# Main scores and tail scores placed elsewhere among the transposed units of an attention kernel

## The diff under test

The units T_M30 and T_M21 change places in the ring. On PE, the main scores of the next pair come right behind the corner, ahead of M30; M21 follows; the tail scores are made in two halves, one behind M21 and one behind M31, ahead of the tail transposes. ScalarE takes exponential 3 ahead of emptying the tail, and empties the row unit ahead of exponential 5. VectorE writes X ahead of emptying M1, and takes maxima 0 to 4 ahead of emptying M21. The ninth maximum gets a wait for the tail's transposes.

```diff
@@ -129,7 +129,7 @@
 
 
         TURNS = 10
-        T_M0, T_M1, T_M20, T_M21, T_M30, T_M31, T_TAIL, T_REST, T_PHI, T_ROW = range(TURNS)
+        T_M0, T_M1, T_M20, T_M30, T_M21, T_M31, T_TAIL, T_REST, T_PHI, T_ROW = range(TURNS)
         BY_ACT = [T_M0, T_M20, T_M30, T_TAIL, T_REST, T_PHI, T_ROW]
         BY_DVE = [T_M1, T_M21, T_M31]
 
@@ -466,21 +466,21 @@
                 empty_main(p, T_M30, 3, 0)
                 if more:
                     exps(p + 1, 2)
+                    exps(p + 1, 3)
                 else:
                     split_x(0, 0, 0)
                     split_x(0, 0, 1)
                 empty_tail(p)
-                if more:
-                    exps(p + 1, 3)
-                else:
+                if not more:
                     split_x(0, 0, 2)
                     split_x(0, 0, 3)
                 empty_rest(p)
                 empty_phi(p)
                 if more:
                     exps(p + 1, 4)
+                empty_row(p)
+                if more:
                     exps(p + 1, 5)
-                empty_row(p)
                 if more:
                     exps(p + 1, 6)
                     exps(p + 1, 7)
@@ -587,6 +587,8 @@
                 if m < FULL:
                     over, dst = mask[:, D + MAIN + P - n:], prob[:, e, tri(m) * P:tri(m) * P + n]
                 else:
+                    if p:
+                        dve.wait_ge(t_full, TURNS * (p - 1) + T_TAIL + 1)
                     over, dst = mask[:, 0:S], ptail[:, D:]
                 nc.vector.tensor_tensor_reduce(out=dst, in0=src, in1=over, scale=-SCALE, scalar=BIG, op0=ALU.add,
                                                op1=ALU.min, accum_out=negmax[:, p % 2, c:c + 1]).then_inc(s_read, 1)
@@ -666,23 +668,22 @@
             dve.wait_ge(made, 12)
             for p in range(NPAIR):
                 more, more2 = p + 1 < NPAIR, p + 2 < NPAIR
-                empty_second(p)
                 if p:
                     to_x(p - 1)
+                empty_second(p)
                 rows(p, 0)
                 rows(p, 1)
                 if more:
-                    maximum(p + 1, 0)
-                    maximum(p + 1, 1)
-                empty_main(p, T_M21, 2, 1)
+                    for c in range(4):
+                        maximum(p + 1, c)
                 rows(p, 2)
                 rows(p, 3)
                 if more:
-                    maximum(p + 1, 2)
-                    maximum(p + 1, 3)
+                    maximum(p + 1, 4)
+                empty_main(p, T_M21, 2, 1)
                 empty_main(p, T_M31, 3, 1)
                 if more:
-                    for c in range(4, 8):
+                    for c in range(5, 8):
                         maximum(p + 1, c)
                 if more2:
                     low_k(p + 2)
@@ -773,21 +774,25 @@
                         pe.wait_ge(s_read, NB * p)
                 if s == 3:
                     pe.wait_ge(x_free, p)
-                if s < FULL:
-                    for part, (a, b_) in enumerate(three_of):
-                        for e in range(2):
-                            r = slice(e * D, e * D + D)
-                            at, n = score_at(s, e)
-                            last = nc.tensor.matmul(flat[:, at:at + n], a[r, s * P:(s + 1) * P], b_[r, D:D + n],
-                                                    start=(part == 0), stop=(part == 2), skip_group_check=True)
-                else:
+                for part, (a, b_) in enumerate(three_of):
+                    for e in range(2):
+                        r = slice(e * D, e * D + D)
+                        at, n = score_at(s, e)
+                        last = nc.tensor.matmul(flat[:, at:at + n], a[r, s * P:(s + 1) * P], b_[r, D:D + n],
+                                                start=(part == 0), stop=(part == 2), skip_group_check=True)
+                if s:
+                    last.then_inc(s_full, 1)
+
+            def score_tail(p, half):
+                i = p % 2
+                if half == 0:
                     pe.wait_ge(s_read, NB * p + 4)
-                    at, n = score_at(s, 0)
-                    for c0, c1 in ((0, HALF), (HALF, S)):
-                        for part, (a, b_) in enumerate(three_of):
-                            last = nc.tensor.matmul(flat[:, at + c0:at + c1], a[:, MAIN:], b_[:, c0:c1],
-                                                    start=(part == 0), stop=(part == 2))
-                if s:
+                at, _n = score_at(FULL, 0)
+                c = slice(half * HALF, (half + 1) * HALF)
+                for part, (a, b_) in enumerate(((qlo[i], khi[i]), (qhi[i], klo[i]), (qhi[i], khi[i]))):
+                    last = nc.tensor.matmul(flat[:, at + c.start:at + c.stop], a[:, MAIN:], b_[:, c],
+                                            start=(part == 0), stop=(part == 2))
+                if half == 1:
                     last.then_inc(s_full, 1)
 
             def room(p, u):
@@ -878,22 +883,26 @@
                 last.then_inc(values_done, 1)
 
             pe.wait_ge(made, 12)
-            for s in range(FULL + 1):
+            for s in range(FULL):
                 score(0, s)
+            score_tail(0, 0)
+            score_tail(0, 1)
             for p in range(NPAIR):
                 more = p + 1 < NPAIR
                 turn_both(p, T_M0, 0)
                 turn_both(p, T_M1, 1)
                 turn_corner(p)
-                turn_one(p, T_M21, 2, 1)
                 if more:
                     for s in range(FULL):
                         score(p + 1, s)
                 turn_one(p, T_M30, 3, 0)
+                turn_one(p, T_M21, 2, 1)
+                if more:
+                    score_tail(p + 1, 0)
                 turn_one(p, T_M31, 3, 1)
+                if more:
+                    score_tail(p + 1, 1)
                 turn_tail(p)
-                if more:
-                    score(p + 1, 4)
                 turn_rest(p)
                 turn_phi(p)
                 turn_row(p)
```

## What the kernel has to compute

```python
# q, k, v: (4, 8, 576, 64) float32
scores = scale * q @ k.T                    # causal mask, 576 x 576 for each of 32 heads
a = exp(scores - scores.max(-1)); a /= a.sum(-1) + 1e-9
local = a @ v
q_p = where(q > 0, q, exp(q) - 1) + 1
mem_out = (q_p @ M_prev) / (q_p @ z_prev + 1e-6)
g = sigmoid(beta)
x = g * mem_out + (1 - g) * local           # as (2304 tokens, 512)
x = gate1(x @ w_in) @ w_out                 # 512 -> 2048 -> 512; 0 below -1, (h+1)^2/4, h above 1
out = silu(x @ w_in2) @ w_out2              # 512 -> 2048 -> 512
```

## Where the time went without the edit

| what | value |
|---|---|
| time, median of 3 runs | 1030.61 us (1030.39 to 1030.94) |
| profiled execution, its own time | 1031.17 us |
| its span | 1029.4 us |
| PE busy | 1004.5 us, 98% |
| VectorE (DVE) busy | 488.0 us, 47% |
| ScalarE (ACT) busy | 413.8 us, 40% |
| GpSimd (POOL) busy | 273.8 us, 27% |
| stretch 100 to 150 us: PE, DVE, ACT, POOL busy | 48.63, 44.37, 39.19, 45.76 us |

### Its profile

How to read it: one execution, slowest core, us unless ns; L and a number is a source line. 1 busy time by engine, 2 the same in 40 slices (tenths; PEclk the granted TensorE clock), 3 DMA queues, 4 the chain that set the end, 5 groups by cost and what they waited for, 6 DMA issues and landing times.

```text
span 1029.4 us, 16413 instructions
## 1 busy us (share of the span) xinstructions
PE 1004.5 (98%) x6256; PEld 921.8 (90%) x6256; DVE 488.0 (47%) x1063; ACT 413.8 (40%) x935; POOL 273.8 (27%) x276
## 2 busy tenths in 40 slices
PE   4999999999999999999999999999999999999998
PEld 3777777779999999999999999999999999999997
DVE  5888888855444354443444443323223233232322
ACT  4777777753233233332333554323222222232222
POOL 6899999878400000000000565000000000000000
PEclk8999999999999999999999999999999999999999
DMA  5455555412200000000000342000000000000000
GB/s 170 141 150 148 148 147 147 123 52 83 62 1 1 1 0 0 0 0 0 1 1 1 103 124 72 1 8 24 1 31 0 0 31 0 31 1 1 32 1 31
DMA packets 30204, 48.02 MB, mean 47 GB/s; under 512 B 3264, under 2 KB 13504, under 8 KB 30144
## 3 DMA queue, kind: packets, MB, share of 16 engines
q1 hardware_dynamic: 27584, 38.81, 12.5%
q0 software_dynamic: 2560, 8.39, 3.0%
HBM read 42.47 MB, written 4.72 MB: 46 GB/s over the span
## 4 chain that ended last, share of the span: by engine, by line
PE 95%; DVE 2%; ACT 1%; DMA 1%; POOL 1%; issue 0%; SPq 0%; DVEq 0%; POOLq 0%; ACTq 0%
PE ps L907 26%; PE ps L906 26%; PE ps L905 26%; PE ps L875 4%; PE ps L781 3%; PE ps L801 3%; PE ps L850 2%; PE ps L863 2%; PE ps L788 1%; DVE probT L639 1%; PE ps L826 1%; PE ps L843 1%; ACT probT L422 1%; PE ps L836 0%; DMA qraw<-in_qT 0%
## 5 line engine op out<-in xcount | busy, mean ns | idle before, releaser
L907 PE MATMUL ps<-xparts,W 128*128 128x384 f32 x768 | 257.8, 336 | 0.0
L905 PE MATMUL ps<-xparts,W 128*128 128x384 f32 x768 | 257.6, 335 | 0.0
L906 PE MATMUL ps<-xparts,W 128*128 128x384 f32 x768 | 257.2, 335 | 0.0
L719 DVE TENSOR_TENSOR glo<-act_t,ghi 128x384 fp32r<-128x384 f32 x192 | 110.8, 577 | 221.0 <-ACT ghi L504 221.0
L504 ACT CAST ghi<-act_t 128x384 fp32r<-128x384 f32 x192 | 98.7, 514 | 230.1 <-PE ps L907 211.7
L301 POOL TENSOR_TENSOR W<-stage,W 128x512 fp32r<-128x512 f32 x64 | 83.0, 1306 | 324.8 <-ACT W L546 321.6
L905 PEld LDWEIGHTS ps<-xparts,W 128*128 128x128 f32 x768 | 144.2, 188 | 4.2
L906 PEld LDWEIGHTS ps<-xparts,W 128*128 128x128 f32 x768 | 144.2, 188 | 4.1
L907 PEld LDWEIGHTS ps<-xparts,W 128*128 128x128 f32 x768 | 144.1, 188 | 0.0
L905 PE MATMUL ps<-ghi,W 128*128 128x384 f32 x384 | 128.3, 334 | 0.0
L906 PE MATMUL ps<-glo,W 128*128 128x384 f32 x384 | 128.3, 334 | 0.0
(11 more groups left out here) (103 smaller groups left out, 1367.8 us busy)
## 6 DMA issues: line engine op xcount, KB each, us to landing
qraw<-in_qT SPq DMA_DIRECT2D x16, 320.0 KB, 3.2
vn<-in_vN SPq DMA_DIRECT2D x16, 320.0 KB, 5.9
kraw<-in_kT SPq DMA_DIRECT2D x16, 288.0 KB, 2.7
qn<-in_qN SPq DMA_DIRECT2D x16, 288.0 KB, 2.8
zb<-in_zN SPq DMA_DIRECT2D x32, 144.0 KB, 3.7
out_x<-ostage SPq DMA_DIRECT2D x18, 256.0 KB, 2.0
stage<-in_moe_w_in POOLq DMA_DIRECT2D x16, 256.0 KB, 3.6
stage<-in_moe_w_out POOLq DMA_DIRECT2D x16, 256.0 KB, 3.6
```

Of the source, the lines that this page charges most:

```text
L719: nc.vector.tensor_tensor(glo[:, f % SLOTS, :], a, ghi[:, f % SLOTS, :].bitcast(F32), ALU.subtract).then_inc(glo_done, 1)
L905: nc.tensor.matmul(dst, w_lo_, x_hi_, start=first, stop=False)
L906: nc.tensor.matmul(dst, w_hi_, x_lo_, start=False, stop=False)
L907: return nc.tensor.matmul(dst, w_hi_, x_hi_, start=False, stop=last)
```

## Forecast, written ahead of the run

TensorE's path with its ring-bank stops was taken to bound the attention phase: 0.34 + 0.48 - 0.2 = 0.62 us a period over 14 or 15 periods, 8.7 to 9.3 us. 1030.6 - 9.0 = 1021.6 us, between 1018.5 and 1027.0.

## On the chip

The edit saved 0.61% of the run time.

The changed kernel took 1024.48 us in the median of four runs (1023.85 to 1025.09); the kernel before took 1030.7 us beside it. The ratio is 0.9939, 95% interval 0.9923 to 0.9955: 4.6 to 7.9 us off, 6.2 us in the middle. The prediction was 1021.6 us in a range of 1018.5 to 1027.0, so the direction and the range held and the gain was two thirds of the forecast one.

What follows compares the result with a forecast made beforehand.

Steps and rivals of the forecast that it cites:

- what bounds the phase: Attention phase: no engine fills the 12.67 us pair period; TensorE's ring stops, 0.34 us before M21 and 0.48 before tail, go.
- stop waiting for the scores: VectorE before the first maximum: scores start about 0.8 us earlier, closing the 0.5 us it idles.
- nothing in the dense layers: Dense layers behind attention: none of the 8.7 to 9.3 us gain there; same work, start moves forward with the last pair.
- the size of what was removed: TensorE's path in each pair: stops of 0.34 us before M21 and 0.48 us before the tail transposes removed.
- what was given back: Ahead of phi: tail and rest transposes back to back, waiting for ScalarE to empty the tail, estimated 0.2 us.
- cover the emptying of M30 and M21: Tail scores as two halves between M21, M31 and the tail hide those copies, removing the 0.48 us stop.
- the sum for one period: TensorE's path in one pair: 0.34 + 0.48 - 0.2 = 0.62 us off.
- one steady period by 14 or 15: Whole attention phase: the 0.62 us gain over 14 or 15 periods gives 8.7 to 9.3 us.
- The strongest way to the other side: VectorE empties M21, M31 late, ScalarE delays phi: 0.2 us a period slower, 1033.5 us; slower by over 0.2%: chance 0.06.

## Looking back

### Why the prediction was right in direction and a third too large

**The main cause.** The kernel became 6.2 us faster (1030.7 to 1024.48 us) because TensorE, which has no slack in the attention phase, waits less in each pair for a bank of the transposition ring: two stops of 0.34 and 0.48 us went, and three of 0.17 to 0.18 us came. The next pair's main scores now stand right behind the corner, and two units changed places. The pair's period fell from 12.68 to 12.39 us, 3.97 us over 14 periods. The rest came at the ends of the phase: 2.21 us in the first pair, 0.69 us in the last, 0.46 us ahead of the first copies, by the two profiled executions, whose spans differ by 7.3 us, more than the medians do. With the main scores moved and nothing else, the kernel took 1027.71 us at a period of 12.56 us; with everything but the two tail halves, 1025.13 us at 12.46 us. What the new ring order is worth without the new orders of VectorE and ScalarE was not tried.

**Right: what bounds the phase.** The prediction said that TensorE's stops for the ring lie on its path, and that the stops of 0.34 us ahead of M21 and 0.48 us ahead of the tail go. They went. It also said that VectorE would stop waiting for the scores; that wait, 0.5 us a pair, went too.

**Right: nothing in the dense layers.** From the first dense matmul to the end of the span it was 1029.4 - 223.15 us before and 1022.1 - 215.82 us after, 806.3 us both times.

**Right: the size of what was removed.** The sum took 0.34 + 0.48 = 0.82 us from the idle time of the weight load (PEld), and such time costs what it reads. The weight load's busy and idle time together are the period. These are fourteen whole pairs of the kernel before, of the changed one, and of the changed one with three copies cut to half their blocks and one small VectorE instruction left out (window, its length, then busy us and instructions of PE, PEld, DVE, ACT, POOL, clock, DMA share, GB/s):

```profile
34.46:211.94 177.48, 172.34 (x1697) 134.52 (x1694) 155.72 (x447) 139.13 (x392) 159.54 (x152) 1.00 0.50 141
31.79:205.31 173.52, 172.68 (x1698) 135.38 (x1695) 160.83 (x448) 139.13 (x392) 160.08 (x152) 1.00 0.50 145
30.61:199.12 168.51, 168.05 (x1699) 135.46 (x1695) 161.01 (x434) 133.13 (x392) 161.30 (x154) 1.00 0.55 150
```

The idle time is 177.48 - 134.52 = 42.96 us, or 3.07 us a pair, in the first; 2.72 us in the second; 2.36 us in the third. From the second to the third it fell by 0.36 us with the loads as long as before, and the period fell by 0.36 us as well (173.52 / 14 to 168.51 / 14). A single stop shows the same: in the kernel with the tail scores whole behind the tail, PE stops ahead of M31 for 0.58 us by the weight load and 0.35 us by the matmul, and the unit comes 0.59 us later than what stands in its place in the changed kernel (1.33 against 0.74 us behind the first transpose of M30).

**Wrong: what was given back.** The prediction said that the tail halves "cover the emptying of M30 and M21" and counted one new stop of 0.2 us, ahead of phi. There are three. The cover ahead of M31 is three transposes and three matmuls, and ScalarE's copy of M30 (0.59 us) outlasts it by 0.18 us. The rest waits 0.18 us for VectorE's copy of M31 (0.69 us), a wait the prediction did not name, and phi 0.17 us for the tail's copy, close to the forecast 0.2 us. Ahead of phi the kernel before had 0.06 us already (130.58 - 130.52):

```profile
130.32 0.20 PEld L836 LDWEIGHTS ps<-sident,rwt 128*64 128x64 f32 x4
...
130.58 0.42 PEld L843 LDWEIGHTS ps<-ident,phs 128*128 128x128 f32 x4
```

So the new idle time is 0.18 + 0.18 + 0.17 - 0.06 = 0.47 us. With the tail scores in two halves, the weight loads themselves also take 0.06 us a pair more (135.38 - 134.52 = 0.86 us over 14 pairs). The step that failed is this term of the sum for one period: 0.34 + 0.48 - 0.2 = 0.62 us was forecast, and 0.82 - 0.47 - 0.06 = 0.29 us is what these rows give, against 0.28 us measured. With the three copies cut and the small instruction left out, as above, the period was 12.04 us and the time 1018.02 us.

**The tail halves did little.** With both halves put back behind the tail, one stop of 0.58 us ahead of M31 replaces the 0.47 us of the three, the weight loads are 0.05 us a pair shorter, and the period is 12.46 in place of 12.39 us. Work put into one gap was cover taken from the next.

**Missed, in the other direction: the first and last pairs.** The forecast multiplied one steady period by 14 or 15. The first pair gained 2.21 us: PE no longer stopped 1.46 us for a late VectorE, and it ran more of its work at a granted clock of 1.00, where the kernel before had 0.50 until after 26 us. How much each of the two gave was not separated. The main scores moved alone already took the first pair from 16.60 to 15.27 us. In the last pair the matmuls of the rest waited 1.03 us for GpSimd before, and 0.28 us for VectorE's copy of M31 after. These 2.9 us made up for part of the missing 9.0 - 4.0 = 5.0 us. Nothing in the prediction stands for them, so that the time came as near as 2.9 us to the forecast is in part luck: the periods alone would have given 1030.7 - 4.0 = 1026.7 us, at the edge of the range.

**The strongest way to the other side did not come.** It said that VectorE, with maxima 0 to 4 in a row, would empty M21 and M31 late. VectorE waited for the transposes of both (0.18 and 0.45 us ahead of its copies in one pair), so it was early, and ScalarE waited 0.60 us for the tail's transposes, so it did not hold phi up by coming late.

### What to carry to other kernels

Where two ring banks are emptied by other engines, matmuls moved between the units shift the cover and do not add any: list, for each unit, the copy that it waits for, its length, and what stands between, for all units and not only for the two whose stops the profile names. Take the cost of a stop from the idle time of the weight load, or from the start of one matmul to the start of the next, and not from the matmul's own idle time: one stop read 0.58 us at the weight load and 0.35 us at the matmul, and cost 0.59 us. Add up the idle time over whole pairs as well, since a gap of 0.06 to 0.11 us is in no list of waits. Reckon the first and the last turn of a pipeline by their own rows, as there the waits and the clock differ from the steady ones.

### What the runs showed of the hardware that was not expected

A VectorE instruction over nine columns became four times as long for where it fell in time. It is the one that adds 1e-9 to the row sums. Before, it starts at 125.38 us, as GpSimd's subtraction ends (124.20 + 1.27 = 125.47 us), and lasts 0.16 us; in every second pair it starts a little earlier against that subtraction and lasts 0.32 to 0.35 us. After, in the timeline of VectorE and of GpSimd:

```profile
120.08 0.65 DVE L613 TENSOR_SCALAR den<-rowsum 128x9 f32<-128x9 f32 x1
...
119.42 1.27 POOL L301 TENSOR_TENSOR W<-stage,W 128x512 fp32r<-128x512 f32 x1
```

It starts in the middle of GpSimd's instruction and ends at 120.73 us, 0.04 us after it; in every second pair it lasts 0.84 to 0.90 us. Another small one ends the same way, 0.03 us after GpSimd's weighting of v (in the kernel before it lasts 0.44 us too):

```profile
130.14 0.44 DVE L603 TENSOR_SCALAR mden<-mden 128x9 f32<-128x9 f32 x1
...
128.72 1.83 POOL L330 TENSOR_TENSOR vn<-vn,local 128x640 f32<-128x640 f32 x1
```

The Trainium skill, "SBUF — State Buffer", section "Who interferes with whom", says that a VectorE `tensor_scalar` in a 2-port mode and a GpSimd instruction share one pair of ports, and that the second to issue is blocked until the first has finished. This case's trace agrees, as far as it shows: 0.65 us in place of 0.16 us, with the end tied to GpSimd's. In which mode the instruction ran, no trace shows.

The instruction grew from 3.6 to 10.2 us in sum over the 16 pairs, 6.6 us, while others grew shorter, so it explains the 5.6 us by which VectorE's busy time grew. It explains none of the outcome: left out, the time was 1024.91 us and the period 12.39 us, since VectorE then waited 0.74 us a pair for the scores. With the ring's stops shortened as well, the same instruction was worth 12.29 - 12.04 = 0.25 us a period in the later pairs and 1022.38 - 1018.02 = 4.4 us in all, part of which lies ahead of the second pair, where the start varies. What a stretched instruction costs depended on what else bound the pair.
